# Recurrence of a gated linear attention: embedding by one transfer and TensorE, two buffers of state sums, queries scaled ahead of the decay, mask in halves

**Profile.** One profiled execution on the slowest core, in us unless ns is written; L12 is line 12 of the kernel. 1 busy time (PEld: TensorE's weight loads), 2 busy tenths in 40 slices (PEclk: granted clock), 3 DMA queues, 4 the chain that ended last, 5 costly groups with the idle time before them and its releaser, 6 DMA issues.

```text
span 710.8 us, 15886 instructions
## 1 busy us (share of the span) xinstructions
PE 696.1 (98%) x5814; PEld 631.8 (89%) x5814; DVE 332.0 (47%) x568; ACT 290.6 (41%) x559; POOL 175.4 (25%) x191
## 2 busy tenths in 40 slices
PE   6999999999999999999999999999999999999997
PEld 5888878899999999999999978988989989889887
DVE  5778899689554554546556431312213112112121
ACT  6678889443443543445535432123022022121220
POOL 3256667101502012000000012033042051150242
PEclk9999999999999999999999999999999999999999
DMA  7777988262854345423344230000000010000001
GB/s 212 205 222 223 272 244 224 67 183 61 272 155 129 96 133 152 151 77 109 92 129 133 89 90 1 1 22 23 0 33 11 0 45 0 11 33 0 23 22 44
DMA packets 73060, 70.85 MB, mean 100 GB/s; under 512 B 20520, under 2 KB 61480, under 8 KB 73024
## 3 DMA queue, kind: packets, MB, share of 16 engines
q1 hardware_dynamic: 69952, 60.95, 29.3%
q0 software_dynamic: 3072, 9.44, 4.2%
HBM read 60.88 MB, written 9.49 MB: 99 GB/s over the span
## 4 chain that ended last, share of the span: by engine, by line
PE 85%; DMA 5%; SPq 3%; issue 3%; DVE 2%; POOL 2%; ACT 1%; POOLq 0%; ACTq 0%; DVEq 0%
PE b_a L782 10%; PE b_a L784 10%; PE b_a L783 10%; PE bank L782 9%; PE bank L784 9%; PE bank L783 9%; PE b_y L782 6%; PE b_y L783 6%; PE b_y L784 6%; DMA e_all<-last_rows 3%; PE b_y L737 2%; PE bank L748 2%; PE b_a L703 1%; PE bank L874 1%; PE b_y L715 1%
## 5 line engine op out<-in xcount | busy, mean ns | idle before, releaser
L656 POOL TENSOR_TENSOR p_lo<-prod,p_hi 128x512 fp32r<-128x512 f32 x42 | 54.0, 1285 | 333.2 <-ACT p_hi L1163 333.2
L1160 ACT COPY a_sb<-b_a 128x512 f32<-128x512 f32 x48 | 28.3, 589 | 218.2 <-PE bank L784 218.2
L1557 DVE TENSOR_TENSOR prod<-bank,a_sb 128x512 f32<-128x512 f32 x48 | 33.2, 692 | 165.7 <-ACT a_sb L1160 165.7
L1113 ACT ACTIVATE h_hi<-b_a 128x432 fp32r<-128x432 f32 x64 | 34.1, 532 | 124.3 <-PE b_a L784 111.8
L1513 DVE SCALAR_TENSOR_TENSOR h_lo<-b_a,h_hi 128x432 fp32r<-128x432 f32 x64 | 38.9, 607 | 96.0 <-ACT h_hi L1113 94.5
L1188 DVE TENSOR_TENSOR w_lo<-w_raw,w_hi 128x768 fp32r<-128x768 f32 x72 | 67.9, 956 | 5.4 <-ACT w_hi L1076 1.2
L784 PE MATMUL b_a<-x_hi,w_lo 128*128 128x432 f32 x192 | 68.7, 358 | 0.0
L782 PE MATMUL b_a<-x_hi,w_hi 128*128 128x432 f32 x192 | 68.7, 358 | 0.0
L783 PE MATMUL b_a<-x_lo,w_hi 128*128 128x432 f32 x192 | 68.7, 358 | 0.0
L1076 ACT CAST w_hi<-w_raw 128x768 fp32r<-128x768 f32 x72 | 58.5, 833 | 0.0
L782 PE MATMUL b_a<-m_hi,w_hi 128*128 128x512 f32 x144 | 56.1, 390 | 0.6 <-DVE w_lo L1188 0.6
(11 more groups left out here) (244 smaller groups left out, 1576.8 us busy)
## 6 DMA issues: line engine op xcount, KB each, us to landing
w_raw<-sets SPq DMA_DIRECT2D x80, 192.0 KB, 4.0
w_raw<-sets SPq DMA_DIRECT2D x40, 384.0 KB, 4.4
ring_all<-qkvf SPq DMA_DIRECT2D x24, 384.0 KB, 4.3
ring_fc<-qkvf SPq DMA_DIRECT2D x24, 192.0 KB, 4.6
ring_all<-qkvf SPq DMA_DIRECT2D x24, 192.0 KB, 3.9
x_recurrence<-x_all SPq DMA_DIRECT2D x24, 192.0 KB, 3.8
w_sb<-w_t SPq DMA_DIRECT2D x8, 512.0 KB, 5.3
wo_sb<-w_out SPq DMA_DIRECT2D x8, 192.0 KB, 4.8
```

The lines of the kernel that those rows point to most:

```text
L656: pool.tensor_tensor(p_lo[:, f, :], prod[:, f % 2, :], p_hi[:, f, :].bitcast(F32), ALU.subtract).then_inc(pl_done, 1)
L1113: act.activation(h_hi[:, f % 2, 0:SW], b_h[f % 2][:, 0:SW], ACT.Relu).then_inc(hh_done, 1)
L1160: act.copy(a_sb[:, f % 2, :], b_a[f % 2][:]).then_inc(as_done, 1)
L1557: dve.tensor_tensor(prod[:, f % 2, :], b_b[f % 2][:], a_sb[:, f % 2, :], ALU.mult).then_inc(pr_done, 1)
```

**Starting point.**

| | us |
|---|---|
| median of 3 runs | 711.57 |
| lowest and highest | 710.40, 714.72 |
| the profiled execution | 712.53 |
| its span, first to last instruction | 710.8 |
| busy: TensorE, VectorE, ScalarE, GpSimd | 696.1, 332.0, 290.6, 175.4 |
| mean granted TensorE clock | 0.997 |

**Reference program.**

```python
# 1. recurrence: q, k, v, f_logit of shape (4, 8, 768, 48)
f = 1.0 / (1.0 + np.exp(-f_logit))
for t in range(S):
    state = f[:, :, t, :, None] * state + np.einsum('bhd,bhe->bhde', k[:, :, t], v[:, :, t])
    y[:, :, t] = np.einsum('bhd,bhde->bhe', q[:, :, t], state)
# 2. x = y as (3072, 384): 8 experts, each token to the one of highest logit
xn = x / (norm(x) + 1e-6);  en = expert_emb / (norm(expert_emb) + 1e-6)
logits = xn @ en.T / tau                      # expert_emb (8, 384)
out[mask] = gate_w[mask, None] * (np.maximum(x[mask] @ w1[e], 0.0) @ w2[e])
# 3. dense
h = (x @ w1) * (x @ w2) @ w3;  out = h @ w_out
```

**Change tried.**

- SyncE: `emb` is loaded by one transfer of 8 rows into `emb_rows` (in `scratch`), issued behind `load_qk(0)`; the 8 turning transfers go. `load_v` waits for `kv_done` (counted by `update_products`) alone. Two waits for `s_done` come ahead of the last `load_last`.
- TensorE: `turn_embedding` in step -1 writes the turned embedding to PSUM by 8 matmuls of 8 rows with the identity; the 4 `warm` matmuls of that step go, and so does the wait ahead of `rows_and_logits(0)`. Step 0 waits for `emb_done` ahead of the first products.
- VectorE: `take_embedding` copies it into `pick` in 2 instructions, in step -1 behind `scale_k(0)`. `s_sum` has two buffers, and `carry(i)` waits for one `decay` less. `mask` is split: half 0 ahead of `take_rows`, half 1 behind it. `scale_experts` moves from the end of step 23 to the start of step 24.
- GpSimd: `scale_q` ahead of `decay`.
- ScalarE: the square root of the embedding's norms moves from the end of step 22, ahead of `square(21)`, to step 23 behind `copy_yT(22)`.

```diff
-    early("free", [P, DM])
+    s_sum = early("s_sum", [P, 2, NP, D])
+    emb_rows = scratch[0:E, 0:DM]
         def load_v(i, r):
-            need(sp, y_done, i - RING + 1)
-            need(sp, s_done, i - RING + 1)
+            need(sp, kv_done, i - RING + 1)
...
         load_qk(0, 0)
+        sp.dma_start(emb_rows, emb).then_inc(emb_in, 16)
         load_f(2, 2)
...
-        sp.wait_ge(pick_done, 2)
-        for h in range(H):
-            place = h // NP * HP
-            sp.dma_start(pick[place:place + D, h % NP, D:],
-                         emb[:, h * D:(h + 1) * D].rearrange("e d -> d e"), allow_slow_non_contiguous=True
-                         ).then_inc(emb_in, 16)
...
         for i in range(NT - 2, NT):
+            sp.wait_ge(s_done, i - RING)
             load_last(i - 1, (i - 1) % RING)
             save_last(i, i % RING)
+        sp.wait_ge(s_done, NT - B)
         load_last(NT - 1, (NT - 1) % RING)
...  # GpSimd, decay and step
-            pool.tensor_tensor(state[:, r % 4], s_sum[:], last.unsqueeze(2).to_broadcast([P, NP, D]), ALU.mult
+            pool.tensor_tensor(state[:, r % 4], s_sum[:, r % 2], last.unsqueeze(2).to_broadcast([P, NP, D]), ALU.mult
...
+            if (i := tile_of(s, 1, 1)) is not None:
+                scale_q(i, r + 1)
             if (i := tile_of(s, -2)) is not None and not (isinstance(i, int) and i >= NT - B):
                 decay(i, r + 2)
-            if (i := tile_of(s, 1, 1)) is not None:
-                scale_q(i, r + 1)
...  # TensorE
+        def turn_embedding():
+            pe.wait_ge(emb_in, 16)
+            for h in range(H):
+                place = h // NP * HP
+                mm = pe.matmul(b_x[place:place + D, h % NP * E:(h % NP + 1) * E], emb_rows[:, h * D:(h + 1) * D],
+                               ident[0:E, 0:E], start=True, stop=True)
+            mm.then_inc(emb_at, 1)
...
-                warm({-3: 16, -2: 0, -1: 4}[s])
+                warm({-3: 16, -2: 0, -1: 0}[s])
+            if isinstance(s, int) and s == -1:
+                turn_embedding()
...
-                if isinstance(i, int) and i == 0:
-                    pe.wait_ge(emb_in, 16 * H)
                 rows_and_logits(i)
...
                     pe.wait_ge(pads_done, 3)
+                    pe.wait_ge(emb_done, 2)
...  # ScalarE, step
                 copy_yT(i)
+            if isinstance(s, int) and s == NT - 1:
+                act.wait_ge(rl_done, NORM_AT + 1)
+                act.activation(rt[:, 64 + NT:64 + NT + E], nsq[:, NT:NT + E], ACT.Sqrt).then_inc(norm_done, 1)
...
-            if isinstance(s, int) and s == NT - 2:
-                act.wait_ge(rl_done, NORM_AT + 1)
-                act.activation(rt[:, 64 + NT:64 + NT + E], nsq[:, NT:NT + E], ACT.Sqrt).then_inc(norm_done, 1)
...  # VectorE
+        def take_embedding():
+            dve.wait_ge(emb_at, 1)
+            for c in range(2):
+                dve.tensor_copy(pick[c * HP:c * HP + D, :, D:],
+                                b_x[c * HP:c * HP + D, 0:NP * E].rearrange("d (k e) -> d k e", k=NP)
+                                ).then_inc(emb_done, 1)
...
-            need(dve, s_done, i)
-            dve.tensor_tensor(s_sum[:], state[:, r % 4], b_up.rearrange("p (j e) -> p j e", j=NP), ALU.add
+            need(dve, s_done, i - 1)
+            dve.tensor_tensor(s_sum[:, r % 2], state[:, r % 4], b_up.rearrange("p (j e) -> p j e", j=NP), ALU.add
...
+            if isinstance(s, int) and s == -1:
+                take_embedding()
             if isinstance(s, int) and s == NT:
+                scale_experts()
                 find_flag()
+            if (i := tile_of(s, 0)) is not None:
+                mask(i, 0)
             if (i := tile_of(s, -1)) is not None:
                 take_rows(i, (r + RING - 1) % RING)
             if (i := tile_of(s, 0)) is not None:
-                mask(i)
+                mask(i, 1)
...
-                scale_experts()
```

More of the change, by code:

```diff
@@ L183, in build @@
     scratch = early("scratch", [P, 8 * NT * E])
-    s_sum = early("s_sum", [P, NP, D])
+    early("behind_scratch", [P, NP * D])
     e_all = early("e_all", [P, NT, NP])
@@ L311, in build @@
     masks_done, pads_done = sem("masks_done"), sem("pads_done")
-    const_one, const_done, pick_done, emb_turned, en_sq_done, ones_done = (sem(n) for n in (
-        "const_one", "const_done", "pick_done", "emb_turned", "en_sq_done", "ones_done"))
+    const_one, const_done, emb_at, emb_done, emb_turned, en_sq_done, ones_done = (
+        sem(n) for n in ("const_one", "const_done", "emb_at", "emb_done", "emb_turned", "en_sq_done", "ones_done"))
     clamp_done, ef_done, lg_done, ll_done, cum_done, quarters, ec_done, exp_done = (sem(n) for n in (
@@ L1217, in copy_kT, with mask @@
             dve.tensor_copy(kT[:, r % 2].rearrange("p j t -> p (j t)"), b_kT[:]).then_inc(kT_done, 1)
-        def mask(i):
+        def mask(i, j):
             dve.wait_ge(a_done, i + 1)
             need(dve, y_done, i)
[L1222 to L1226, removed]
+            dve.tensor_tensor(am[:].rearrange("p g (c j) t -> p g c j t", c=2)[:, :, :, j, :],
+                              b_a01.rearrange("p g (c j t) -> p g c j t", c=2, t=P)[:, :, :, j, :],
+                              upto[:].unsqueeze(1).unsqueeze(1).to_broadcast([P, 2, 2, P]), ALU.mult
+                              ).then_inc(am_done, 1)
+        def take_embedding():
[4 more added lines that the diff above has]
+                                ).then_inc(emb_done, 1)
         def carry(i, r):
             dve.wait_ge(kv_done, i + 1)
-            need(dve, s_done, i)
-            dve.tensor_tensor(s_sum[:], state[:, r % 4], b_up.rearrange("p (j e) -> p j e", j=NP), ALU.add
+            need(dve, s_done, i - 1)
+            dve.tensor_tensor(s_sum[:, r % 2], state[:, r % 4], b_up.rearrange("p (j e) -> p j e", j=NP), ALU.add
                               ).then_inc(sum_done, 1)
@@ L1265, in step @@
             if isinstance(s, int) and s == 2:
-                dve.wait_ge(emb_in, 16 * H)
+                dve.wait_ge(emb_done, 2)
                 dve.tensor_tensor(en_sq[:], pick[:, :, D:], pick[:, :, D:], ALU.mult).then_inc(en_sq_done, 1)
@@ L1316, in _ @@
             dve.tensor_copy(pick[c * HP:c * HP + D, :, 0:D],
-                            ident[c * HP:c * HP + D, c * HP:c * HP + D].unsqueeze(1).to_broadcast([D, NP, D])
-                            ).then_inc(pick_done, 1)
+                            ident[c * HP:c * HP + D, c * HP:c * HP + D].unsqueeze(1).to_broadcast([D, NP, D]))
         dve.sem_inc(wo_lo_done, 2)
```

**Outcome.** The edit saved 1.1% of the run time.

The changed kernel takes 703.75 us (median of 4 runs, 703.49 to 704.73), the kernel before on the same chip 710.99 (709.48 to 714.72). The ratio is 0.9893, with an interval from 0.9853 to 0.9933: faster by 1.1%. 702.3 was forecast, in a range from 700.5 to 707.0. The profiled execution took 703.49 us against 712.53, and its span is 701.7 against 710.8: 9.1 us less, where the sum had 9.7.

A forecast was written before the change was run, and what follows sets the result against it. TensorE, busy 696.1 of 710.8 us, was taken to bound the kernel; embedding delay +0.2, tile 1 to 2 -3.85, 19 steps -5.58, mask halves 0 and end -0.45 gave -9.7 us: 702.3 us, range 700.5 to 707.0.

The forecast's parts named there:

- the sum: Whole kernel: the predicted gains and costs of all parts of the change added up, -9.68, or -9.7 us.
- 6.2 us: Tile 2 to 21: 19 steps at TensorE's floor of 4.96 us would gain 6.22; 5.58 was counted.
- 3.85 us for a wait of 2.06: Tile 1 to 2: without the embedding's wait the step falls from 8.81 us to the floor of 4.96, -3.85.

**What to carry to other kernels.**

Before all time above a floor is given to one cause, list the steps one by one and name what each holds: here 2.3 of 6.2 us stood in steps with pauses and in a product done once, and the edit wasn't aimed at either. Where a queue waits for work that hangs on a later entry of the same queue, free one link and look whether the others still matter; here the load of v alone did it. A wait read from one profile may be of a different length in the next, and where the clock falls behind it the price nearly doubles (3.85 us for a wait of 2.06), so such a step deserves a range and not a point.

**What the runs showed of the hardware.**

- Packets of 16 KB that carry instructions come while the kernel runs: nine from 13.67 to 58.39 us, one about every 5.6 us at 249 matmuls and weight loads a step. None comes in the later passes of the loop, up to 120.9 us. Beside DMA engines that are 0.86 busy, single steps with a pause behind such a packet were 0.2 to 1.3 us longer and others not at all. That TensorE waits for its instructions there is inferred.
- Waits of 1.25 and 1.39 us left the granted clock at 1.00, one of 2.06 us did not. But the clock also fell once at the start, to 0.77 over 6 to 12 us, without any wait for the embedding. TensorE had been idle for 1.14 us ahead of 8.25 us there, and for 1.03 us ahead of 8.18 us in the second run of the changed kernel, which kept its clock. In "TensorE: Matmul & The Clock Gate", Part 1, the Trainium skill has an idle TensorE lose its rate; these rows agree with that as far as it goes, and don't show which gap of that start did it.
